# Retention, channel mixing and spatial gating on one core: first transfers issued from two engines and partly held back, zero matmuls at the start, and the splits at two seams moved

### What does this kernel compute?

```
# attention: B=2, H=8, S=768, D=64, by time step
state = gamma * state + k_t (x) v_t ;  y_t = (1/sqrt(D)) * q_t @ state      -> x [2, 768, 512]
# channel mixing: U [768, 32], V [32, 768], w_ch1 [512, 2048], w_ch2 [2048, 512]
h  = x^T @ U @ V ;  u = x + h^T ;  x = u + relu(u @ w_ch1) @ w_ch2
# spatial gating: w_in [512, 1024], w_spatial [768, 768], w_out [512, 512]
h = relu(x @ w_in) ;  u, v = halves of h
v_n = (v - mean(v)) / sqrt(var(v) + 1e-6)
out = (u * (w_spatial @ v_n + b_spatial)) @ w_out
```

### Which lines change?

Seven edits, in order of the program:

1. ScalarE issues two of the first transfers (the second chunk group of q and k, and the first decay table). SyncE issues the rest of item 0, and then waits: for the first half of K and V before it issues the q and k of item 1, and for the last part of item 0 before all that follows.
2. The identity gets a semaphore of its own, and is issued ahead of U, V and the values of item 1.
3. The first four slices of `w1` are no longer loaded ahead of the loop. The loads in the loop each bring the slices one group earlier, and the last group is issued behind the loop. The first two slices are then waited for by their own group.
4. The splits of U and V move from ahead of slot 1 into slot 1, on ScalarE and VectorE.
5. TensorE does two matmuls of a 128x512 tile of zeros (in plain fp32, into a bank that is not yet in use) ahead of the first scores, and two more behind them. VectorE zeroes the tile first.
6. At the seam of attention and channel mixing, the last turn goes in front of the last quarter of the first slice's first product (before: behind it), and the copies and splits around it are put in that order.
7. At the seam of the last input projection and the spatial stage, the two first splits of `vn` (batch 0 alone) wait for the two earlier tiles of tokens only. They stand ahead of the last normalisation on VectorE, and ahead of the rounding of `w_out` on ScalarE.

```
@@ sync
             sp.dma_start(att[0][:, 0:2, 0:P], first[:, 0:2, 0:P]).then_inc(qk_first, 16)
-            sp.dma_start(att[0][:, 0:2, P:HS], first[:, 0:2, P:HS]).then_inc(qk_group, 16)
-            load_tab(0, 0)
             sp.dma_start(att[0][:, 2:4, 0:HS], first[:, 2:4, 0:HS]).then_inc(kv_group, 16)
             sp.dma_start(att[0][:, 2:4, HS:S], first[:, 2:4, HS:S]).then_inc(v_loaded[0], 16)
             sp.dma_start(att[0][:, 0:2, HS:S], first[:, 0:2, HS:S]).then_inc(qk_loaded[0], 16)
+            sp.wait_ge(kv_group, 16)
             load_qk(1, 1)
+            sp.wait_ge(qk_loaded[0], 16)
             load_tab(0, 1)
+            sp.dma_start(ident[:, :], eye).then_inc(eye_loaded, 16)
+            sp.dma_start(urep[:, :, :], u_rep).then_inc(cst_loaded, 16)
+            load_v(1, 1)
             sp.dma_start(vraw[:, :], v_rep).then_inc(vraw_loaded, 16)
-            load_v(1, 1)
-            sp.dma_start(urep[:, :, :], u_rep).then_inc(cst_loaded, 16)
-            sp.dma_start(ident[:, :], eye).then_inc(cst_loaded, 16)
-            sp.dma_start(w1raw[:, 0:4, :], w1[:, 0:4, :]).then_inc(w1_loaded, 16)
...
-                sp.dma_start(w1raw[:, bass.ds(4 * j + 4, 4), :], w1[:, bass.ds(4 * j + 4, 4), :]
+                sp.dma_start(w1raw[:, bass.ds(4 * j, 4), :], w1[:, bass.ds(4 * j, 4), :]
                              ).then_inc(w1_loaded, 16)
+            sp.dma_start(w1raw[:, FT - 4:FT, :], w1[:, FT - 4:FT, :]).then_inc(w1_loaded, 16)
@@ scalar
+            first = attn[0, :, :].rearrange("p (a s) -> p a s", a=4)
+            act.dma_start(att[0][:, 0:2, P:HS], first[:, 0:2, P:HS]).then_inc(qk_group, 16)
+            act.dma_start(tab[0][:, :], decay[0, :, :]).then_inc(tab_loaded[0], 16)
...
                 sc_copy(i, 1)
+                if i == 1:
+                    act.wait_ge(cst_loaded, 16)
+                    nc.scalar.activation(ust[:, :, :], urep[:, :, :], ACT.Copy).then_inc(ust_hi, 1)
                 p_round(i - 1)
+                if i == 1:
+                    act.wait_ge(vraw_loaded, 16)
+                    nc.scalar.activation(vst[:, :], vraw[:, :], ACT.Copy).then_inc(v_hi, 1)
...
             xt_copy(0, 0, 0)
-            act.wait_ge(vraw_loaded, 16)
-            nc.scalar.activation(vst[:, :], vraw[:, :], ACT.Copy).then_inc(v_hi, 1)
             xt_copy(0, 1, 0)
-            act.wait_ge(cst_loaded, 32)
-            nc.scalar.activation(ust[:, :, :], urep[:, :, :], ACT.Copy).then_inc(ust_hi, 1)
...
-                    act.wait_ge(w1_loaded, 64)
+                    act.wait_ge(w1_loaded, 16)
...
             split_u(0, range(3, 4))
+            xn_copy(NI - 1, 1)
+            act.wait_ge(w1_loaded, 64)
             for t in range(NT):
                 n0 = t * FT
                 relu_hid(n0, 0)
-                if t == 0:
-                    xn_copy(NI - 1, 1)
...
+            def round_v(m):
+                b, d = m // CT, m % CT
+                if m == 0:
+                    act.wait_ge(vn_done, CT * (NT - 1))
+                if m == CT:
+                    act.wait_ge(vn_done, CT * NT)
+                if m >= 2:
+                    act.wait_ge(sp_done, m - 1)
+                nc.scalar.activation(vh[m % 2][:, :, :], vn[:, b * NC:(b + 1) * NC, d * P:(d + 1) * P],
+                                     ACT.Copy).then_inc(vh_done, 1)
...
+            round_v(0)
+            round_v(1)
             act.wait_ge(wout_loaded, 16)
             for d in range(CT):
                 nc.scalar.activation(wouth[:, d, :], woutraw[:, d, :], ACT.Copy).then_inc(wout_hi, 1)
-            relu_in(NT - 1, range(CT, 2 * CT - 1))
...
-            act.wait_ge(vn_done, TOK // P)
-            round_v(0)
-            relu_in(NT - 1, range(2 * CT - 1, 2 * CT))
-            round_v(1)
+            relu_in(NT - 1, range(CT, 2 * CT))
@@ vector
+            nc.vector.memset(raw(hh[0])[:, :], 0.0).then_inc(idle_zeroed, 1)
...
                 mask_a(i, 1, k, pair)
+                if i == 1:
+                    (the rest of ust, L650 to L653, put here)
                 states(i, 0, NC - 2, k)
                 states(i, NC - 2, NC - 1, k)
                 p_rest(i - 1)
+                if i == 1:
+                    (the rest of vst, L646 to L649, put here)
...
             mask_a(NI - 1, 0, 1, NI // 2 - 1)
+            rest_w1(0, 0, 0)
...
-            rest_u(0, range(0, 2))
-            rest_w1(0, 0, 0)
-            rest_u(0, range(2, 3))
+            rest_u(0, range(0, 3))
             u_add(NI - 2, NI // 2 - 1, 0)
+            rest_w1(1, 1, 1)
             rest_u(0, range(3, 4))
             xn_rest(NI - 1, 0)
-            rest_w1(1, 1, 1)
+            xn_rest(NI - 1, 1)
             for t in range(NT):
                 n0 = t * FT
                 rest_hid(n0, 0)
-                if t == 0:
-                    xn_rest(NI - 1, 1)
...
-            normalise(NT - 1)
...
-            dve.wait_ge(vn_done, TOK // P)
             rest_v(0)
             rest_v(1)
+            normalise(NT - 1)
@@ tensor
-                pe.wait_ge(cst_loaded, 32)
+                pe.wait_ge(eye_loaded, 16)
...
+            def keep_busy(n):
+                for _ in range(n):
+                    mm(h_ps[:, :], raw(hh[0])[:, 0:P], raw(hh[0])[:, :], start=True, stop=True)
+
+            pe.wait_ge(idle_zeroed, 1)
+            keep_busy(2)
             scores(0, 0, 0, 0)
+            keep_busy(2)
             pe.wait_ge(zeroed, 2)
             kv(0, 0, NC - 2, 0, 0)
...
-            def ch1(n, t, k, new=False):
+            def ch1(n, t, k, new=False, cs=range(CT)):
...
-                ch1(n0, t, 0, new=True)
                 if t == 0:
+                    ch1(0, 0, 0, True, range(0, CT - 1))
                     turn(NI - 1, 1, 1)
+                    ch1(0, 0, 0, True, range(CT - 1, CT))
+                else:
+                    ch1(n0, t, 0, new=True)
```

More of the change, by code:

```diff
@@ L153, in retention_mlp_spatial_gating_kernel @@
         cst_loaded = sem("cst_loaded")
+        eye_loaded = sem("eye_loaded")
         w1_loaded = sem("w1_loaded")
@@ L161, in retention_mlp_spatial_gating_kernel @@
         zeroed = sem("zeroed")
+        idle_zeroed = sem("idle_zeroed")
         v_hi = sem("v_hi")
@@ L545, in out_copy @@
                                          out_ps[(2 * c + h) % 4][:, 0:HS], ACT.Copy).then_inc(out_sb, 1)
-            act.wait_ge(vn_done, TOK // P)
+            act.wait_ge(wsp_loaded, 48)
+            act.wait_ge(w2_lo, NT * FT)
+            act.wait_ge(w1_lo, NT * FT)
+            for s in range(NC):
+                src = wsp_raw[:, s, :] if s < NC - 1 else wsp_raw5[:, 0, :]
+                nc.scalar.activation(wsph[:, s, :], src, ACT.Copy).then_inc(wsp_hi, 1)
+                if s >= NC - CT:
+                    relu_in(NT - 1, range(s - NC + CT, s - NC + CT + 1))
             round_v(0)
-            relu_in(NT - 1, range(2 * CT - 1, 2 * CT))
             round_v(1)
+            act.wait_ge(wout_loaded, 16)
+            for d in range(CT):
+                nc.scalar.activation(wouth[:, d, :], woutraw[:, d, :], ACT.Copy).then_inc(wout_hi, 1)
+            relu_in(NT - 1, range(CT, 2 * CT))
             for b in range(B):
@@ L627, in slot @@
                 mask_a(i, 1, k, pair)
+                if i == 1:
+                    dve.wait_ge(cst_loaded, 16)
+                    dve.wait_ge(ust_hi, 1)
+                    nc.vector.tensor_tensor(ust[:, :, 3 * R:P], urep[:, :, 3 * R:P], raw(ust)[:, :, 3 * R:P],
+                                            ALU.subtract).then_inc(ust_lo, 1)
                 states(i, 0, NC - 2, k)
@@ L630, in slot @@
                 p_rest(i - 1)
+                if i == 1:
+                    dve.wait_ge(vraw_loaded, 16)
+                    dve.wait_ge(v_hi, 1)
+                    nc.vector.tensor_tensor(vst[R:2 * R, :], vraw[R:2 * R, :], raw(vst)[R:2 * R, :],
+                                            ALU.subtract).then_inc(v_lo, 1)
                 decay_q(i + 1, 1 - k, (i + 1) // 2)
@@ L644, in _ @@
             decay_q(1, 1, 0)
[L646 to L653, removed]
             for i in range(1, NI - 1):
@@ L922, in ch1 @@
                     pe.wait_ge(hid_lo, n - 1)
-                for c in range(CT):
+                for c in cs:
                     if new:
@@ L929, in ch1 @@
                     m = mm(hid_ps[k][:, :], w1l[k][:, s], uth[t % 2][:, c, :], start=False, stop=(c == CT - 1))
-                m.then_inc(ch1_done, 1)
+                if cs[-1] == CT - 1:
+                    m.then_inc(ch1_done, 1)
             def ch2(n, k, first=False, last=False):
```

### What does the profiler show before the change?

How to read it: one execution, slowest core, us unless ns; L and a number is a source line. 1 busy time by engine, 2 the same in 40 slices (tenths; PEclk the granted TensorE clock), 3 DMA queues, 4 the chain that set the end, 5 groups by cost and what they waited for, 6 DMA issues and landing times.

```text
span 486.2 us, 7182 instructions
## 1 busy us (share of the span) xinstructions
PE 472.6 (97%) x2736; PEld 405.6 (83%) x2736; DVE 200.9 (41%) x339; ACT 169.3 (35%) x301; POOL 101.6 (21%) x87
## 2 busy tenths in 40 slices
PE   4999989999999999999999999999999989999997
PEld 3788878888888888888888888888888879999997
DVE  3888886322326533222223531223222873521530
ACT  1444355323336424323233413233232741222212
POOL 1554521232223211222222111222221050000000
PEclk9999999999999999999999999999999999999999
DMA  7999932600000000000000005000002000011003
GB/s 287 414 319 319 330 138 90 256 0 0 0 1 1 0 1 0 0 0 0 0 1 2 0 1 226 0 0 0 0 0 88 0 1 1 1 65 66 0 1 129
DMA packets 8150, 33.30 MB, mean 68 GB/s; under 512 B 832, under 2 KB 2496, under 8 KB 5824
## 3 DMA queue, kind: packets, MB, share of 16 engines
q1 hardware_dynamic: 8128, 32.98, 18.3%
HBM read 29.84 MB, written 3.15 MB: 68 GB/s over the span
## 4 chain that ended last, share of the span: by engine, by line
PE 89%; DVE 4%; DMA 4%; SPq 1%; ACT 1%; issue 1%; POOLq 0%; POOL 0%; DVEq 0%
PE bank L1022 10%; PE bank L937 9%; PE bank L939 9%; PE bank L938 9%; PE bank L927 9%; PE bank L929 9%; PE bank L928 9%; PE bank L1037 7%; PE bank L951 2%; PE bank L956 2%; PE bank L952 2%; DMA ident<-eye 2%; PE bank L817 2%; DMA w1raw<-w 2%; PE bank L983 1%; PE bank L982 1%
## 5 line engine op out<-in xcount | busy, mean ns | idle before, releaser
L338 POOL TENSOR_TENSOR w2l<-w2raw,w2h 128x512 fp32r<-128x512 f32 x48 | 63.9, 1332 | 214.2 <-ACT w2h L437 214.2
L670 DVE SCALAR_TENSOR_TENSOR hl<-bank,hh 128x512 fp32r<-128x512 f32 x48 | 33.2, 691 | 167.8 <-ACT hh L443 167.8
L927 PE MATMUL bank<-uth,w1h 128*128 128x512 f32 x192 | 75.0, 391 | 0.9 <-DVE utl L660 0.7
L929 PE MATMUL bank<-uth,w1l 128*128 128x512 f32 x192 | 74.7, 389 | 0.0
L928 PE MATMUL bank<-utl,w1h 128*128 128x512 f32 x192 | 74.7, 389 | 0.0
L937 PE MATMUL bank<-hh,w2h 128*128 128x512 f32 x192 | 74.7, 389 | 0.0
L938 PE MATMUL bank<-hl,w2h 128*128 128x512 f32 x192 | 74.7, 389 | 0.0
L939 PE MATMUL bank<-hh,w2l 128*128 128x512 f32 x192 | 74.7, 389 | 0.0
L443 ACT ACTIVATE hh<-bank 128x512 fp32r<-128x512 f32 x48 | 28.7, 598 | 89.1 <-PE bank L929 89.1
L437 ACT ACTIVATE w2h<-w2raw 128x512 fp32r (+1 forms) x48 | 30.2, 630 | 66.3 <-PE bank L939 66.3
L927 PEld LDWEIGHTS bank<-uth,w1h 128*128 128x128 f32 x192 | 36.1, 188 | 8.9 <-DVE utl L660 1.1
(11 more groups left out here) (86 smaller groups left out, 682.9 us busy)
## 6 DMA issues: line engine op xcount, KB each, us to landing
att<-attn SPq DMA_DIRECT2D x7, 1152.0 KB, 8.5
w1raw<-w SPq DMA_DIRECT2D x4, 1024.0 KB, 7.9
w2raw<-w SPq DMA_DIRECT2D x4, 1024.0 KB, 8.4
att<-attn SPq DMA_DIRECT2D x10, 384.0 KB, 5.8
out_T<-stage SPq DMA_DIRECT2D x7, 384.0 KB, 2.3
tab<-decay SPq DMA_DIRECT2D x8, 258.0 KB, 5.0
winraw<-w_in SPq DMA_DIRECT2D x1, 2048.0 KB, 11.4
wsp_raw<-w_sp SPq DMA_DIRECT2D x1, 1920.0 KB, 7.3
```

What stands on the lines that cost most here:

```text
L338: nc.gpsimd.tensor_tensor(w2l[k][:, :], w2raw[:, f, :], raw(w2h[k])[:, :], ALU.subtract).then_inc(w2_lo, 1)
L670: nc.vector.scalar_tensor_tensor(out=hl[k][:, :], in0=hid_ps[k][:, :], scalar=0.0, in1=raw(hh[k])[:, :], op0=ALU.max, op1=ALU.subtract).th ...
L927: mm(hid_ps[k][:, :], w1h[k][:, s], uth[t % 2][:, c, :], start=(c == 0), stop=False)
L929: m = mm(hid_ps[k][:, :], w1l[k][:, s], uth[t % 2][:, c, :], start=False, stop=(c == CT - 1))
```

### How long did it take before?

| | |
|---|---|
| median of 3 runs | 486.95 us (486.57 to 487.26) |
| the profiled execution's own time | 487.95 us |
| its span in the profile | 486.2 us |
| TensorE matmul busy | 472.6 us (97%) |
| VectorE, ScalarE, GpSimd busy | 200.9, 169.3, 101.6 us |
| DMA: moved, share of 16 engines | 33.30 MB, 18.5% |
| chain of waits, by engine | PE 89%, DVE 4%, DMA 4%, the rest 3% |
| granted TensorE clock | 1.0 |

### What was predicted before the run?

TensorE was taken as the bound except where the change acts, where it waits for others. Gains of 3.0 + 1.1 + 1.1 = 5.2 us off 486.95 gave 481.8 us, range 479.9 to 484.0.

### What happened to the run time?

Run time stayed within half a per cent, down by 0.42%.

| | before | after |
|---|---|---|
| median of 20 runs of each | 487.75 us | 485.66 us |
| ratio of after to before | | 0.9958, 95% interval 0.9950 to 0.9966 |
| span in the profile | 486.2 us | 484.0 us |
| TensorE matmul busy | 472.6 us | 475.5 us (98%) |
| granted TensorE clock | 1.0 | 1.0 |

The change makes the kernel faster by 0.42%, 2.1 us. The forecast was 5.2 us less, 481.8 us, and its range ended at 484.0 us. TensorE is busier by 2.9 us: the zero matmuls add 6.1 us (3.78 and 2.28), and all other matmuls together show 3.2 us less.

A forecast was written before the change was run, and what follows sets the result against it.

The forecast's parts named there:

- the start: From the first state products through slot 1: 3.0 us gained, 2.2 before those products and 0.8 in slot 1.
- the last seam: Last input projection to spatial stage: the 1.3 us wait for the first split of `vn` goes; counted as 1.1 us.
- The 0.2 us loss: Last input projection to spatial stage: splits ahead of ScalarE's emptying of the projection's banks may stop TensorE 0.2 us.
- The first half: Ahead of slot 1: first state products 2.2 us earlier, net of zero matmuls that may overrun the data by some tenths.
- The second half: Slot 1, too long by 1.27 us: 0.8 us taken back, with the splits of U and V on a nearly full VectorE.
- Late transfers: Attention slots: late table or `w2` stretches six slots 0.8 us each, q and k stall slot 1; 488.5 us, slower 0.03.
- The first seam: Attention to channel mixing: 0.6 us wait for a copy goes, 0.7 us wait for `u` is filled; counted as 1.1 us.
- late `w2`: Slower case: `w1` megabyte moved to the end of attention makes a table or `w2` late; 488.5 us, slower 0.03.

### Why was the prediction wrong: a gain of 2.3 us at the start was made, and slots 1 to 3 took it back on VectorE?

The forecast was 5.2 us less in three parts, 3.0 at the start, 1.1 at the seam of attention and channel mixing, and 1.1 at the seam of the last input projection and the spatial stage. Measured were 2.1 us (ratio 0.9958, 0.9950 to 0.9966).

**The main cause of the measured gain is the last seam.** With the two first splits of `vn` put ahead of the last normalisation, and nothing else changed, the kernel took 486.22 us against 487.66, a ratio of 0.9966 (0.9952 to 0.9979). In the changed kernel TensorE's wait for that split is gone, and the spatial stage starts 2.14 us sooner than before where the lead just ahead of it was 0.64. So the term was 1.5 us and not 1.1. The 0.2 us loss that was set against it, ScalarE late in emptying the projection's banks, did not come. And the wait, read as 1.32 us, was worth 1.5: the last projection's matmuls show 0.39 us of busy time each but follow one another every 0.23, so the idle time starts only after the next one was due.

**The step that failed is the start.** It said that the first state products would start 2.2 us sooner, and that of the 1.27 us by which slot 1 was too long (1.20 with both starts read from the timeline) 0.8 would come back. The lead was 2.27 us when slot 1 started and 0.22 when slot 4 did, and even the 0.22 is no gain that can be told from chance: two kernels with the start of the kernel before reached slot 4 at 38.38 and 38.41, the changed kernel at 38.38.

The first half met its size by luck. The state products started 0.28 us later than before, behind the zero matmuls, and slot 0 then took 4.20 us (8.96 to 13.16) in place of 6.75. With the zero matmuls left out, the state products started at 7.36 and slot 1 at 14.97. So the zero matmuls overran the data by 1.6 us, where some tenths were forecast. The other edits of the start brought 1.3 us at the state products and 0.5 at slot 1. The zero matmuls brought 1.8 at slot 1, by faster products in slot 0, for which the sum had no term.

The second half was wrong in sign: slot 1 became 0.45 us longer. The forecast had named the cause, the splits of U and V on a VectorE that is nearly full in the slot, and left 0.47 us of the 1.27 for them. Their two rests cost 2.3 us over slots 1 to 3. With these two instructions left out, slots 1 to 3 took 8.29, 7.33 and 7.32 us in place of 8.97, 8.57 and 7.68, slot 4 started with a lead of 2.55 us, and the kernel took 483.68 us, a ratio of 0.9920 (0.9903 to 0.9936).

Why 1.40 us of work costs 2.3 us is in the order of the instructions. TensorE waits 1.24 us in slot 1 for the rest of U, where 0.7 is left, for ScalarE's rounding of U, when the rests are left out. The rest of V starts at 20.49 us, GpSimd's decay of K at 20.66, and VectorE's decay of q, now second, at 21.47: it takes 2.06 us, where it took 0.83 before and does so again when it comes first. `u` of item 0 is then added at 23.56, 1.43 us after slot 2 has begun, where before the change it was added 0.07 ahead of its slot 2; TensorE's turn waits 0.7 us for the bank, the masks are late, and some of it is still missing in slot 3.

Without the rests, `u` was added at 21.40. The difference of 2.2 us adds up on VectorE: 0.77 of waiting for the rounding of U, 0.45 and 0.95 for the rests, and 1.23 more for the decay of q, less the 1.20 us that VectorE had stood idle for slot 2's table. This is the working that would have sized the term: VectorE's instructions of slot 1 laid end to end, with what each waits for and what GpSimd does beside it.

**Late transfers were the rival, and are not the cause.** The table for slot 2 took 7.08 us to land and kept GpSimd idle for 2.87 us. But it landed at the same 20.5 us in the run without the two rests, where slots 2 and 3 had their full pace. They are close to being one, though: with the first megabyte of `w1` back ahead of the loop, the q and k of slot 2 came late and TensorE reached slot 4 0.62 us later.

**The first seam brought 0.45 us in place of 1.1, because of the moved `w1`.** The reordering itself was sized nearly right: with both seams' edits on the kernel before, the stretch from the scores of slot 7 to the last product with V took 17.70 us in place of 18.93, 1.23 us less. In the changed kernel it took 18.48. There two groups of `w1` and the first two of `w2`, 4 MB, are issued together at the end of the loop (before: one group of `w1`, 3 MB), and these are ScalarE and TensorE in its timeline:

```profile
67.41 0.48 ACT L389 ACTIVATE xT<-bank 128x384 f32<-128x384 f32 x1
...
69.20 0.63 ACT L445 ACTIVATE w2h<-w2raw 128x512 fp32r<-128x512 f32 x1 [1.31 <-DMA w2raw<-w]
69.74 0.47 ACT L393 ACTIVATE xn<-bank 128x384 fp32r<-128x384 f32 x1
70.11 0.62 ACT L430 ACTIVATE uth<-u 128x512 fp32r<-128x512 f32 x1
...
71.88 0.47 PE L943 MATMUL bank<-uth,w1h 128*128 128x512 f32 x1 [1.26 <-DVE utl L672]
```

ScalarE stands 1.31 us for `w2`, which is wanted only later, and the split of `u` behind it in its program is wanted now; TensorE waits 1.26 us. With the first slices of `w1` loaded ahead of the loop again, the wait was 0.5 us and the stretch 17.70 us. The prediction had named late `w2` as the way to a slower kernel, and left it out of the sum.

Taken together, the start's edits bring nothing that a time can show: the kernel before with the edits of the two seams alone took 485.81 us, a ratio of 0.9962 (0.9949 to 0.9975), where the changed kernel took 485.66. By the profiles the 2.2 us between the spans before and after are 0.2 us from the start, 0.45 from the first seam and 1.5 from the last.

What stays open: whether the rest of V and U could be made elsewhere without this cost (on ScalarE or GpSimd, or outside slots 1 and 2) was not tried. Without the rests slot 1 is still 1.0 us longer than slot 2; TensorE waits 0.7 us of it for ScalarE's rounding of U and 0.2 for a mask, and no run moved that rounding. The parts of the start (transfers held back, two engines issuing, the identity earlier) were not run one by one.

### What carries over to other kernels?

A lead gained ahead of a pipeline is kept only if the engine that runs just behind the fastest one has slack in the next turns. When one-off work is moved into such a turn, lay that engine's instructions of the turn end to end with it, and look at what each will then run beside, before counting the gain. When a load is moved later, look at which in-order engine will stand in front of it, and at what stands behind that engine's wait. A wait near the end of a chain, with nothing behind it that can absorb the gain, is worth its full length: 1.3 us read as idle, 1.5 us won from start to start.

### What did the runs show of the hardware?

VectorE and GpSimd took turns here rather than shared. While GpSimd multiplied `kd` (1.55 us alone), a VectorE operation with both inputs in SBUF that started after it ended about 0.7 to 0.8 us after GpSimd's end: the decay of q took 2.06 us in place of 0.83 (ending at 23.53, GpSimd at 22.85), and, with the order swapped, the rest of V took 2.17 us in place of 0.95 (23.51, and 22.70). The one that started first kept its time, while GpSimd's `kd` took 2.13 to 2.19 us, and the additions of `u`, with one input in PSUM, kept theirs of 1.02 us for two beside GpSimd. The Trainium skill, "SBUF — State Buffer", section "Who interferes with whom", says that a VectorE instruction with two SBUF inputs contends with a GpSimd instruction that reads SBUF, and that the order of issue decides which blocks; the traces here agree.

The same TensorE work took different times in the first 14 us although the granted clock of these rows reads 1.00, which is 2.4 GHz, from the start. Twelve score matmuls took 1.65 us at 5.16 and 0.94 at 9.57 in the changed kernel, and 1.65 still at 8.88 in the one without zero matmuls; the two pairs of zero matmuls themselves took 3.78 and 2.28 us. What differs ahead of 9 us is that TensorE had been working since 1.45 us in the first, and had stood idle for over 4 us in the other. With the rest of V put behind the decay of q the profile did show the lower level: TensorE stood idle for 2.09 us ahead of 23.66, the granted clock then read 0.50 from 26 to 28 us, which is 1.2 GHz, and twelve score matmuls took 1.66 us at 26.40. That is the time of the slow ones at the start, so the start seems to run at the lower level too, although the rows read 1.00 there; no run here shows that clock directly.
